# Products of ones before the first weights, a new order of the first transfers, and the row sums' least addend on ScalarE

## The edit

TensorE gets seven products of a 128 x 128 tile of ones, ahead of all else; VectorE sets the ones first. The sync queue now issues head 0 too, between pieces of w_out, and all of the first transfers stand in one order. Four quarter pieces of w34 stand ahead of the first scores instead of three, two each in slots 0 and 1, and the other 24 in slots 2 to 22. ScalarE sends head 0's decay rows before it forms the high part of the queries, and VectorE pads head 1's rows before it forms their low part. The copy of the keys for heads 0 and 1 goes from GpSimd to ScalarE, and GpSimd forms head 1's keys after slot 0's division. The 1e-9 is added to the row sums by ScalarE instead of VectorE.

```diff
     def w34_pieces(s):
-        if s < 0:
-            return range(3)
-        return range(3 + s * 29 // B_SLOT, 3 + (s + 1) * 29 // B_SLOT) if s < B_SLOT else range(0)
+        def done(s):
+            return (0, 4, 6, 8)[s + 2] if s < 2 else 8 + (s - 1) * 24 // (B_SLOT - 2)
+        return range(done(s - 1), done(s)) if s < B_SLOT else range(0)
...
             sp.dma_start(first[:, 0:2 * P], w3t[0, :, 0:2 * P]).then_inc(w3_first, 16)
-            sp.dma_start(wout[:, 0, :], w_out[0:P, :]).then_inc(wout_first, 16)
-            sp.dma_start(wout[:, 1, :], w_out[P:2 * P, :]).then_inc(wout_in[0], 16)
-            sp.dma_start(first[:, 2 * P:FT * P], w3t[0, :, 2 * P:FT * P]).then_inc(w3_in[0], 16)
+            load_wout(0)
             load_wout(1)
+            sp.dma_start(first[:, 2 * P:4 * P], w3t[0, :, 2 * P:4 * P]).then_inc(w3_second, 16)
             load_wout(2)
+            load_wout(3)
+            sp.dma_start(first[:, 4 * P:FT * P], w3t[0, :, 4 * P:FT * P]).then_inc(w3_in[0], 16)
+            load_wout(4)
+            load_wout(5)
+            load_qk(0)
+            load_wout(6)
+            load_wout(7)
+            load_w3(1)
+            load_v(0)
             load_qk(1)
-            load_v(0)
+            load_w3(2)
...
-            load_wout(3)
-            load_w3(1)
...
-                if s < FT - 2:
-                    load_w3(s + 2)
+                if s < FT - 3:
+                    load_w3(s + 3)
...
-                if h < 2:
-                    pool.tensor_copy(kb[0:64, side, :], raw[0:64, :]).then_inc(k_twice, 1)
-                    pool.wait_ge(k_twice, h + 1)
...
             head_k_lo(0)
-            head_k(1)
             pair_v(0)
             for s in range(GROUPS):
                 normalise(s)
+                if s == 0:
+                    head_k(1)
...
+            pe.wait_ge(ones_set, 1)
+            for _ in range(7):
+                pe.matmul(ps[:, SC, 0:P], ones[:, :], ones[:, :], start=True, stop=True)
             for w in w34_pieces(-1):
                 w34_piece(w)
...
+            def k_copy(h):
+                act.wait_ge(qk_in[h], 16)
+                act.activation(kb[0:64, h, :], qk_raw[0:64, h, QW:QW + S], ACT.Copy).then_inc(k_twice, 1)
...
+            def add_eps(s):
+                c0, n = 2 * (s % 2), len(UNITS[s % 5])
+                act.wait_ge(expd, units_to(s))
...
+                act.activation(row_inv[:, c0:c0 + n], row_sum[:, c0:c0 + n], ACT.Identity,
+                               bias=eps_col[:, 1:2]).then_inc(summed_eps, 1)
...
-            act.dma_start(qk_raw[:, 0, :], qk[0]).then_inc(qk_in[0], 16)
...
-            head_q(0)
             act.wait_ge(padded, 1)
             for part in range(2):
                 act.wait_ge(parted, part + 1)
                 act.dma_start(kb[64 + part:65 + part, 0, :].bitcast(F32),
                               cum_parts[0:1, part, :].bitcast(F32)).then_inc(cum_in[0], 16)
+            head_q(0)
+            k_copy(0)
...
                     exp(s)
+                    add_eps(s)
...
             def invert_sums(s):
...
-                dve.wait_ge(expd, units_to(s))
-                dve.tensor_scalar(inv, total, 1e-9, None, ALU.add).then_inc(summed_eps, 1)
                 dve.wait_ge(summed_eps, s + 1)
                 dve.reciprocal(inv, inv).then_inc(inv_ready, 1)
...
+            dve.memset(ones[:, :], 1.0).then_inc(ones_set, 1)
...
-            head_q_lo(0)
             pad(1)
+            head_q_lo(0)
```

More of the change, by code:

```diff
@@ L128, in fused_kernel @@
         g_col, _ = at("g_col", [P, KT], F32)
-        eps_col, _ = at("eps_col", [P, 1], F32)
+        eps_col, _ = at("eps_col", [P, 2], F32)
         row_min, _ = at("row_min", [P, 4], F32)
@@ L179, in fused_kernel @@
         padded, clipped = sem("padded"), sem("clipped")
-        warm = sem("warm")
+        warm, ones_set, eps_set = sem("warm"), sem("ones_set"), sem("eps_set")
         f_in, logged, summed, parted, cum_saved = (sem(n) for n in ("f_in", "logged", "summed", "parted", "cum_saved"))
@@ L195, in fused_kernel @@
         o_ps, o_copied, x_part, x_ready = sem("o_ps"), sem("o_copied"), sem("x_part"), sem("x_ready")
-        wout_first = sem("wout_first")
-        wout_in = [sem(f"wout_in{i}") for i in range(4)]
-        w3_first = sem("w3_first")
+        wout_in = [sem(f"wout_in{i}") for i in range(FT)]
+        w3_first, w3_second = sem("w3_first"), sem("w3_second")
         w3_in = [sem(f"w3_in{i}") for i in range(FT)]
@@ L265, in load_qk @@
                     sp.wait_ge(k_ready, h - 1)
+                if 2 <= h < 4:
+                    sp.wait_ge(k_twice, h - 1)
                 sp.dma_start(qk_raw[:, h % 2, :], qk[h]).then_inc(qk_in[h % 2], 16)
@@ L284, in load_w3, with load_wout @@
                 sp.dma_start(w3T[n][:, :, :].rearrange("p f n -> p (f n)"), w3t[n]).then_inc(w3_in[n], 16)
-            def load_wout(i):
-                sp.dma_start(wout[:, 2 * i:2 * i + 2, :],
-                             w_out[2 * i * P:(2 * i + 2) * P, :].rearrange("(i p) n -> p i n", p=P)).then_inc(wout_in[i], 16)
+            def load_wout(fb):
+                sp.dma_start(wout[:, fb, :], w_out[fb * P:(fb + 1) * P, :]).then_inc(wout_in[fb], 16)
             def load_w12(t):
@@ L432, in _ @@
             pool.wait_ge(consts, 4)
+            pool.memset(eps_col[:, 1:2], 1e-9).then_inc(eps_set, 1)
             head_k(0)
             head_k_lo(0)
-            head_k(1)
             pair_v(0)
@@ L453, in _ @@
                 if s == 0:
-                    pool.memset(ones[:, :], 1.0).then_inc(consts, 1)
-                    pool.memset(eps_col[:, :], 1e-6).then_inc(consts, 1)
+                    pool.memset(eps_col[:, 0:1], 1e-6).then_inc(consts, 1)
             for j in range(FT2):
@@ L470, in scores @@
                     pe.wait_ge(padded, 3 if s == 0 else 7)
+                if s in (0, 2):
+                    pe.wait_ge(k_twice, s // 2 + 1)
                 if grp == 0:
@@ L552, in w34_piece @@
                         pe.wait_ge(w34_lo, n - 1)
-                if n == 0 and quarter == 1:
-                    pe.wait_ge(w3_in[0], 16)
+                if n == 0 and quarter in (1, 2):
+                    pe.wait_ge(w3_second if quarter == 1 else w3_in[0], 16)
                 for fb in range(2 * quarter, 2 * quarter + 2):
[L556 to L559, removed]
+                    if n == 0:
+                        pe.wait_ge(wout_in[fb], 16)
                     mm = pe.matmul(ps[:, Y + n % 2, :], w3T[n][:, fb, :], wout[:, fb, :],
@@ L700, in exp @@
                                    accum_out=row_sum[:, col:col + 1]).then_inc(expd, 1)
+            def add_eps(s):
+                c0, n = 2 * (s % 2), len(UNITS[s % 5])
+                act.wait_ge(expd, units_to(s))
+                if s == 0:
+                    act.wait_ge(eps_set, 1)
+                if s >= 2:
+                    act.wait_ge(normed, units_to(s - 2))
+                act.activation(row_inv[:, c0:c0 + n], row_sum[:, c0:c0 + n], ACT.Identity,
+                               bias=eps_col[:, 1:2]).then_inc(summed_eps, 1)
             def pT_hi_part(s):
@@ L756, in rms @@
                 act.activation(rinv[:, :], ps[:, O, 0:CB], ACT.Sqrt, scale=1.0 / DM,
-                               bias=eps_col[:, :]).then_inc(rms_ready, 1)
+                               bias=eps_col[:, 0:1]).then_inc(rms_ready, 1)
             def gate_hi_part(t):
@@ L830, in _ @@
                     head_q(1)
+                    k_copy(1)
                 if s <= B_SLOT:
@@ L841, in _ @@
             copy_o(GROUPS - 1)
-            act.wait_ge(consts, 6)
+            act.wait_ge(consts, 5)
             for m in TAIL_PIECES:
@@ L912, in invert_sums @@
                 c0, n = 2 * (s % 2), len(UNITS[s % 5])
-                total, inv = row_sum[:, c0:c0 + n], row_inv[:, c0:c0 + n]
-                dve.wait_ge(expd, units_to(s))
-                dve.tensor_scalar(inv, total, 1e-9, None, ALU.add).then_inc(summed_eps, 1)
+                inv = row_inv[:, c0:c0 + n]
                 dve.wait_ge(summed_eps, s + 1)
@@ L1043, in _ @@
                               ALU.subtract).then_inc(parted, 1)
+            pad(1)
             head_q_lo(0)
-            pad(1)
             for s in range(SLOTS):
```

## The computation

```python
# q, k, v: (4, 8, 576, 64); f: (4, 8, 576)
scores = q @ k.T / 8;  cum = cumsum(log(clip(f, 1e-4, 1)))
scores = where(causal, -1e9, scores + cum[:, None] - cum[None, :])
attn = exp(scores - max(scores))
x = (attn / (sum(attn) + 1e-9)) @ v            # to (2304, 512)
y = ((x @ w1) * (x @ w2)) @ w3 @ w_out         # 512 -> 1024 -> 512
yn = y / sqrt(mean(y * y) + 1e-6) * rms_g
out = (silu(yn @ w_gate) * (yn @ w_val)) @ moe2_w_out   # 512 -> 1536 -> 512
```

## The kernel as it stood

| what | value |
|---|---|
| median of 3 runs | 993.08 us (992.85 to 993.34) |
| profiled execution, its own time | 992.57 us |
| its span in the trace | 990.8 us |
| TensorE busy | 978.1 us (99%) |
| VectorE, ScalarE, GpSimd busy | 494.7, 418.3, 236.3 us |
| chain that ended last | TensorE 94%, VectorE 2%, others 1% or less |
| TensorE waits for `wout` by transfer (line 560) | 6.4 us in all, 2 times, longest 5.5 us |
| VectorE's add to the sums (line 915) | 80 times, median 161 ns |
| sizes of first transfers | head of queries and keys 608 KB, w3 tile 512 KB, values 320 KB, 128 rows of w_out 256 KB, decays 72 KB |

### Profiler output for the unedited kernel

How to read it: one execution, slowest core, us unless ns; L and a number is a source line. 1 busy time by engine, 2 the same in 40 slices (tenths; PEclk the granted TensorE clock), 3 DMA queues, 4 the chain that set the end, 5 groups by cost and what they waited for, 6 DMA issues and landing times.

```text
span 990.8 us, 17131 instructions
## 1 busy us (share of the span) xinstructions
PE 978.1 (99%) x6378; PEld 910.1 (92%) x6378; DVE 494.7 (50%) x1260; ACT 418.3 (42%) x1017; POOL 236.3 (24%) x312
## 2 busy tenths in 40 slices
PE   7999999999999999999999999999999999999998
PEld 3666899999999999999999999999999999999997
DVE  6788877777777777535567532112112112112211
ACT  4677766566666666434335433113112113112111
POOL 7568665344344434163000000000000000000000
PEclk9999999999999999999999999999999999999999
DMA  8533412222222220031022201001001001001001
GB/s 321 174 141 107 159 50 78 77 77 76 78 71 77 77 78 13 2 97 32 2 71 101 85 1 33 1 1 33 0 0 32 0 0 32 0 0 32 0 0 32
DMA packets 26379, 55.47 MB, mean 56 GB/s; under 512 B 2637, under 2 KB 11981, under 8 KB 26313
## 3 DMA queue, kind: packets, MB, share of 16 engines
q1 hardware_dynamic: 26056, 53.91, 16.7%
q10 hardware_dynamic: 256, 0.70, 0.2%
HBM read 45.30 MB, written 4.87 MB: 51 GB/s over the span
## 4 chain that ended last, share of the span: by engine, by line
PE 94%; DVE 2%; POOL 1%; DMA 1%; issue 1%; ACT 1%; SPq 0%; POOLq 0%; DVEq 0%; ACTq 0%
PE ps L648 30%; PE ps L581 20%; PE ps L658 15%; PE ps L596 10%; PE ps L511 4%; PE ps L560 4%; PE ps L497 4%; PE ps L536 3%; PE ps L527 2%; PE ps L489 2%; PE ps L541 1%; DVE xs L960 1%; DMA wout<-w_out 0%; PE ps L614 0%; POOL wtile L410 0%
## 5 line engine op out<-in xcount | busy, mean ns | idle before, releaser
L648 PE MATMUL ps<-xc,wtile 128*128 128x384 f32 x1728 | 311.1, 336 | 0.0
L648 PEld LDWEIGHTS ps<-xc,wtile 128*128 128x128 f32 x1728 | 301.6, 188 | 5.1
L581 PE MATMUL ps<-xs,wtile 128*128 128x256 f32 x1728 | 226.7, 283 | 0.1
L581 PEld LDWEIGHTS ps<-xs,wtile 128*128 128x128 f32 x1728 | 213.5, 189 | 1.6 <-DVE xs L960 0.3
L1080 DVE TENSOR_TENSOR prod_c<-ps,prod_c 128x384 f32<-128x384 f32 x72 | 40.2, 558 | 293.2 <-PE ps L648 293.2
L658 PE MATMUL ps<-wod,uc 128*128 128x512 f32 x648 | 160.6, 393 | 0.0
L658 PEld LDWEIGHTS ps<-wod,uc 128*128 128x128 f32 x648 | 120.5, 188 | 23.6 <-DVE uc L1083 1.3
L405 POOL TENSOR_SCALAR probs<-probs,row_inv 128x128 f32<-128x128 f32 (+2 forms) x144 | 81.4, 577 | 189.8 <-DVE row_inv L917 189.5
L596 PE MATMUL ps<-us,w 128*128 128x256 f32 x864 | 115.8, 283 | 0.9 <-DVE us L1014 0.9
L699 ACT ACTIVATE probs<-probs,row_min 128x128 f32<-128x128 f32 (+2 forms) x144 | 83.9, 583 | 67.8 <-DVE row_min L907 66.7
L851 ACT ACTIVATE prod_c<-ps 128x384 f32<-128x384 f32 x72 | 35.4, 492 | 180.4 <-PE ps L648 180.4
(11 more groups left out here) (82 smaller groups left out, 1033.0 us busy)
## 6 DMA issues: line engine op xcount, KB each, us to landing
qk_raw<-qk SPq DMA_DIRECT2D x31, 608.0 KB, 3.9
w_raw<-w_gv SPq DMA_DIRECT2D x12, 512.0 KB, 3.2
v_raw<-v_l SPq DMA_DIRECT2D x16, 320.0 KB, 4.3
out<-act_T SPq DMA_DIRECT2D x18, 256.0 KB, 2.7
kb<-ka SPq DMA_DIRECT2D x30, 144.0 KB, 2.3
w_raw<-w SPq DMA_DIRECT2D x8, 512.0 KB, 5.4
w3T<-w3t SPq DMA_DIRECT2D x7, 512.0 KB, 6.0
wo_raw<-wo SPq DMA_DIRECT2D x12, 256.0 KB, 2.7
```

The lines of the kernel that those rows point to most:

```text
L581: mm = pe.matmul(ps[:, up_bank(n), j * CB:(j + 1) * CB], up_w(t, a, j, kt), xs[:, c % 2, b, kt, :], start=(kt == 0 and x == 0), stop=(kt = ...
L648: mm = pe.matmul(ps[:, slot + j, 0:CC], up_w(t, a, j, kt), xc[:, b, kt, :], start=(kt == 0 and x == 0), stop=(kt == KT - 1 and x == 2))
```

## Timing with the edit

The edit hardly moved the run time (+0.34%).

The changed kernel takes 996.75 us (median of 6 runs, 995.75 to 997.35), the kernel before 993.05 us (6 runs, 992.47 to 994.34): a ratio of 1.0034, 95% interval 1.0023 to 1.0044. It became slower by 3.7 us. The execution behind the profile took 995.75 us, the fastest of its six, with a span of 993.9 us.

The account below looks back on a forecast made before the run. TensorE, busy 978.1 of 990.8 us, was taken to bound the kernel. From 993.1 us, 2.7 us gained by the third slot and 0.6 us taken back gave 991.0 us, range 989.7 to 992.9.

Parts of the forecast that it names:

- The lead at the third slot: Start of the kernel up to the third slot: 2.7 us gained, from earlier scores, two more products and less waiting.
- the first scores 0.4 us earlier: At the start: first head's data land near 10.4 us, so the first scores stand near 12.8 us, against 13.24.
- one more weight piece: Before the first scores: eight products done instead of six, two products or 1.7 us gained.
- a wait of 0.88: TensorE's loss of 0.88 us at 15.15 us in the kernel before; most of it was to be gained.
- the later pace: First products, after ones from about 1.2 us: some 0.9 us a product when data come, as for later ones.
- what is given back: Slots 2 to 22: fewer weight pieces shorten them for TensorE by about 0.2 us each; 0.6 us taken back, an estimate.
- ScalarE gains about 0.2 us, off the limit: Each slot: VectorE loses 0.17 us, ScalarE takes on about 0.2 us more work, without limiting the kernel.
- the strongest way to the other side: Slots 11 to 22: GpSimd or ScalarE sets the pace, 2.7 us return, 0.1 us a slot added: about 994.3 us.
- The rows it rested on: Profile rows of the kernel before, within slots 2 to 22: GpSimd busy 9.43 and 9.67 of 10 us.

## Looking back

### Why the prediction was wrong

Forecast were 991.0 us, in a range of 989.7 to 992.9: a gain of 2.7 us at the start, with 0.6 us given back. Measured was 996.75 us against 993.05. A slot, below, is the stretch from the first score product of one of the 80 groups to that of the next, numbered from 0; a weight piece is one of the 32 quarter pieces of w34 = w3 @ w_out, two products, 1.72 us on TensorE.

**The lead at the third slot came, but not as it was summed.** Forecast was a lead of 2.7 us in work: the first scores 0.4 us earlier, one more weight piece (two products, 1.7 us) done by then, and 0.6 us out of a wait of 0.88. In the trace it is 2.4 us: slot 2 begins 2.77 us later (22.51 against 19.74 us), with three more weight pieces done. The first scores came 1.13 us later, not 0.4 earlier (14.37 us, forecast 12.8), because GpSimd starts on the first head at 11.30 us, not 10.4, and needs 2.07 us for the low part. The one piece more is there. Slots 0 and 1 then took 8.14 us with four pieces, against 6.50 with two: 1.8 us of lead, where the 0.6 of the wait was reckoned. One term was 1.5 us too high and another 1.2 us too low, so that the total came near was in part luck. And the products behind the ones did not run at the later pace: the first four records took 2.49 us against 1.88, and the transfers held the eight back (TensorE's weight loads waited for w_out and w3 for 5.3 us in all up to 13 us).

**The step that failed is what is given back.** The prediction let slots 2 to 22 get shorter by about 0.2 us each, took back an estimated 0.6 us, and so treated work done early as time won. The slots did not get shorter. With 24 weight pieces in them instead of 27, TensorE had 5.2 us less to do, and slots 2 to 22 took 89.11 us against 88.90: 5.4 us were given back where 0.6 was reckoned. This is the main cause of the outcome. The kernel before was balanced in these slots: TensorE's work filled them with 0.45 us of idle time, and the softmax chain on the other engines (bias, exponential, sum, reciprocal, division, and the splitting of heads and weights between them) needs nearly as long. The chain that ended last already ran through these engines from 68.7 to 88.7 us there. And in the changed kernel with the add back on VectorE the slots, with 24 pieces, still took 87.63 us. The weight pieces were the filler that hid the chain. With three of them done ahead, TensorE's idle time in these slots rose from 0.45 to 4.18 us (the trace, whose ends of products are modelled, shows 3.7 of the 5.4 us as idle; where the rest lies it does not show).

Meanwhile the chain itself stood 2.77 us later at slot 2: 1.13 us at the first scores, because the first head now queues behind six transfers of w_out, and 1.64 us in slots 0 and 1, which hold two pieces more. So at slot 23 the kernel is 2.98 us behind. With the old spread of pieces put back into the changed kernel, slots 2 to 10 had no idle TensorE again; slots 2 to 22 took 88.71 us with 5.2 us more work in them. And with the add on VectorE, the kernel took 994.05 us with the pieces ahead and 994.30 with the old spread, with intervals that overlap: no gain from doing them early is shown. That last kernel, with only the ones, the transfers and the first copies changed, stands at a ratio of 1.0010 (1.0001 to 1.0019): the new start without the pieces is a small loss by itself.

**"ScalarE gains about 0.2 us, off the limit" was wrong.** The add takes 0.295 us on ScalarE against 0.16 us on VectorE, and once the pieces no longer cover the chain it is on the limit: it stands between the exponentials and the copy of the transposed probabilities, and the reciprocal waits for it. With the add put back on VectorE and all else as changed, the kernel took 994.05 us, a ratio of 1.0009 instead of 1.0034. By the ratios that is about 2.5 us, with 2.05 us of it in the trace by slot 32. In the kernel before the same move alone cost 0.6 to 0.9 us (993.59 us, ratio 1.0006, interval 0.9997 to 1.0015, so not clear of zero). Taken together: without the add the changed kernel is still not faster than before, since its lead of 2.5 us at slot 2 has become a lag of 1.4 us by slot 23; with the add it is clearly slower. The Trainium skill's page "ScalarE: Activation LUTs" (Rules for kernel authors) puts a small operation with a pointer as its bias at some 0.3 us. The trace agrees with 0.295.

**GpSimd was named in the strongest way to the other side, at 994.3 us, and that way was taken, at a higher price.** In that rival GpSimd or ScalarE sets the pace of slots 11 to 22, the 2.7 us return as waits, and 0.1 us a slot is added; its 994.3 us would still have been within 0.2% of the kernel before, and "slower by over 0.2%" had a chance of 0.06. The rows it rested on (GpSimd busy 9.43 and 9.67 of 10 us) were read rightly. With GpSimd's ten subtractions of about 1.4 us in slots 11 to 20, and six later ones, replaced by settings to zero, which leaves the low parts of w1 and w2 out, slots 11 to 22 of the changed kernel fell from 51.97 to 50.18 us and the whole to 994.02 us; the kernel before fell to 991.82 us with the same edit. The gap between them shrank from 3.7 to 2.2 us. So GpSimd's subtractions account for something like 1.5 us of it, with the overlaps with VectorE that they cause. That the rest is the longer chain through ScalarE and VectorE and the later start is argued, not shown: the add and the subtractions were not taken out together, and single waits were not tried one by one.

**Why the chain is so stiff.** Part of it is VectorE's and GpSimd's getting in each other's way. VectorE's low part of a head's queries takes 0.81 us when it begins first (at 52.16 us; GpSimd's subtraction, begun at 52.29, then takes 1.96 us instead of 1.41), and 2.02 us when GpSimd begins 0.06 us ahead (73.17 and 73.23 us). TensorE's wait of 0.80 us at slot 7 follows such an operation of 1.84 us, and its wait of 0.60 us at slot 15 the one of 2.02. The Trainium skill's page "SBUF — State Buffer" (Who interferes with whom) states this as a rule: a VectorE operation with two inputs in SBUF and a GpSimd operation that reads SBUF exclude one another, and whichever begins first holds the port until it is done. The trace agrees with that rule, in both directions. The twelve such operations up to 130 us took 17.1 us in sum after and 14.6 before, so a shift of the order by tenths of a microsecond moves whole microseconds of VectorE's time; that this made a set share of the loss was not shown.

### What to carry to other kernels

An engine that is busy 99% of the span hides how close the others are behind it: before taking filler work out of a stretch, ask how long that stretch takes without the filler, from the chain of the other engines, and count only the difference as gain. Work moved ahead pays only if the stretch it leaves can really shrink; if not, what counts is when the chain begins, and whatever brings the chain's first input later is a loss, as here, where slots 2 to 22 took 89 us with 24 pieces as with 27. A move to an engine with a lower busy share is not free if it stands in a chain: read what the next operation on that engine and the consumer wait for, not the engine's share.

### What the runs showed of the hardware

With the start of the change but only three pieces ahead, and the add on VectorE, TensorE had nothing to do from about 11.3 to 14.7 us. Its granted clock fell to 0.50 (1.2 of 2.4 GHz) between 13 and 14 us, while it was idle, and stayed there through 5 us of work until 20 us; the four records of a piece took 3.62 us instead of 1.88. With the add on ScalarE it was idle from 11.2 to 14.3 us, and the granted clock stood at 0.50 from 14 to 17 us. In the changed kernel, where the fourth piece stood in that gap, the granted clock stayed at 1.00.

In the kernel before, the first products run at half the later pace (0.86 against 0.43 us between records, up to about 11 us) although the granted clock reads 1.00 there: the record of the clock did not show that slow start. Products of ones from 1.06 us on did not end it at once: in the changed kernel with the old spread, weight loads still stood 0.86 us apart at 5.55 and 6.41 us, and 0.43 us apart from 7.20 us on.
